# Value spans issued ahead of pooled rows, and the first feed-forward tile ahead of the last attention transposes

## The chip, the cores and the metric

The kernel runs on one core of one Trainium2 chip. A core has five engines with instruction streams of their own: TensorE (PE; its weight loads are listed as PEld), VectorE (DVE), ScalarE (ACT), GpSimd (POOL) and SyncE (SP). They meet through semaphores, and SP asks for all transfers between the chip's memory and the core's. The metric is the device time of one execution in microseconds. Before the change it is 677.82 us, the median of 3 runs (676.64 to 678.1).

## The reference, cut to what matters

Two forms of attention are added, and two feed-forward layers follow. B is 2, H is 8, S is 576, D is 64; the feed-forward works on 1152 tokens of 512 numbers.

```
q_d, k_d, v_d = mean over 4 neighbouring rows of q, k, v
out_up   = repeat(softmax_attention(q_d, k_d, v_d), 4)      # pooled
out_local = softmax_attention(q, k, v, |i - j| < 4)          # a narrow band
x = tokens(out_up + out_local)                               # 1152 x 512
h = x @ w_in                                                 # 512 x 2048
x = (h * sigmoid(h)) @ w_out                                 # 2048 x 512
p = domain_probs / sum(domain_probs)
out = sum over e of p[:, e] * (relu(x @ w1[e]) @ w2[e])      # 4 experts, 512 x 1024 x 512
```

## The kernel before

**Attention** takes the heads in N = 8 pairs. For each pair n there is:

- `scores(n)`: the mask and the banded scores of 18 groups of 32 queries, into the two banks of the local scores (`SLB`, banks 2 and 3). DVE and ACT make the softmax in place, and DVE writes the probabilities `pl` out (line 559, semaphore `pl_ready`).
- `scores_down(n)`: the pooled scores, into `SDB` (banks 4 and 5), whose probabilities are `pd` (line 571, `pd_ready`).
- `turn_p0(n)` and `turn_p1(n)`: transposes of `pl` (line 659) and `pd` (line 664) into banks 0 and 1. ACT copies them out to `plT` and `pdT` (lines 385 to 404).
- `values(n)`: 36 small products with the value windows `v_win` (line 731) and the pooled ones with `vd` (line 738), into banks 6 and 7. ACT copies the pooled part to `up`, and DVE adds both to `xf` (`final`, line 580).

PE's loop runs the steps s = 2 to 7, two to a pass: scores of pair s, p0 of pair s - 1, values of pair s - 2, p1 of pair s - 1. All other engines have a `step(s)` of their own, written out for each s; the order of the calls in it is the order of their streams, and a wait holds up all that stands behind it on its engine.

SP's `step(s)` asks for q, k of pair s + 1 (`load_qk`, 579 KB, which waits until `scores(s - 1)` and the pooling of pair s - 1 are done), for v of pair s (`load_v`, 288 KB, waits for `vd` of pair s - 2) and for the value windows of pair s - 1 (`load_win`, 2 x 216 KB, waits for `values(s - 3)`), and in some steps for a unit of weights (512 KB).

POOL pools q and k of pair s + 1 (lines 298 to 310), v of pair s - 1 (285 and 290), makes `x_low`, the low part of x that is left when ACT has rounded it to `x_hi` (line 314, one call a pair), and the low parts of the early weight units in quarters (line 328).

**Feed-forward.** Every number is split in a high and a low part, and a product is three matmuls: high by high, high by low, low by high. A tile `f` of the first layer is 12 matmuls of 128 x 384 (`in1`, line 752) into bank `HB + f % 4` (banks 4 to 7); ACT applies SiLU twice, once rounded as `g_hi` and once in place (457, 459), and DVE takes `g_lo` as the difference (596). The second layer adds tile after tile up in banks 0 to 3 (`out1`, line 798). Tile 0 works on 384 tokens of the first batch, so on x of the pairs 0 to 3. From here on PE has nothing to wait for until the end.

The end of attention stands behind PE's loop (lines 781 to 788) and has p0, values and p1 that are left over, with tiles 0 and 1 put between them:

```python
            turn_p0(N - 1, 1)
            values(N - 2, 0, N // 2 - 1)
            pe.wait_ge(xlo_done, XHALF)
            pe.wait_ge(pd_ready, N)
            in1(0, 0)
            turn_p1(N - 1, 1)
            in1(0, 1)
            values(N - 1, 1, N // 2 - 1)
```

Of the kernel before, what the change touches and what calls it, by code (L numbers as in the profile page):

```python
# [6 lines left out]
F32 = mybir.dt.float32  # L7
# [4 lines left out]
ACT = mybir.ActivationFunctionType  # L12
# [7 lines left out]
GB = 4  # L20
# [5 lines left out]
def program(nc, qk, vw, vr, w, probs, out, dims):  # L26
# [16 lines left out]
    N = B * PAIRS  # L43
    NB = 384
# [13 lines left out]
    with ExitStack() as ctx:  # L58
# [18 lines left out]
        g_hi = sb("g_hi", [P, GB, NB], F32R)  # L77
        g_lo = sb("g_lo", [P, GB, NB], F32R)
# [3 lines left out]
        tick = sb("tick", [P, 4])  # L82
# [32 lines left out]
        ps = ctx.enter_context(nc.psum_tensor("ps", [P, 8, 512], F32))  # L115
        TB, SLB, SDB, OUTB = 0, 2, 4, 6
        ACCB, HB = 0, 4
# [8 lines left out]
        tick_set = sem("tick_set")  # L126
# [16 lines left out]
        pl_ready = sem("pl_ready")  # L143
# [5 lines left out]
        pd_ready = sem("pd_ready")  # L149
# [4 lines left out]
        xlo_done = sem("xlo_done")  # L154
# [18 lines left out]
        def stage(n, do):  # L173
            if 0 <= n < N:
                do(n)
# [4 lines left out]
        def x_of(x, n):  # L180
            return x[:, n % KT, (n // KT) * S:(n // KT) * S + S]

        def tile1(blk, f):
            return blk * FT1 + f

# [16 lines left out]
        @block.sync  # L202
        def _(sp):
            def load_qk(n):
                if n >= 2:
                    sp.wait_ge(s_full, n - 1)
                    sp.wait_ge(qkd_ready, 2 * n - 2)
                sp.dma_start(qk_raw[:, n % 2, :], qk[n]).then_inc(qk_in[n % 2], 16)

            def load_v(n):  # L210
                if n >= 2:
                    sp.wait_ge(vd_ready, n - 1)
                sp.dma_start(v_raw[:, n % 2, :, :, :].rearrange("p a r d -> p (a r d)"), vr[n])\
                    .then_inc(v_in[n % 2], 16)

            def load_win(n):
                if n >= 2:
                    sp.wait_ge(pv_done, n - 1)
                for h in range(2):
                    sp.dma_start(v_win[HS * h:HS * h + ROWS, n % 2, :, :].rearrange("p g d -> p (g d)"), vw[n, h])\  # L220
                        .then_inc(vw_in[n % 2], 16)

            def load_unit(slot, src):
                sp.dma_start(w_raw[:, slot, :], src).then_inc(raw_in[slot], 16)

            def early_unit(u):
                if u >= RAW:
                    sp.wait_ge(w_ready, u - RAW + 1)
                load_unit(u % RAW, w[u])

            def step(s):
                stage(s + 1, load_qk)
                stage(s, load_v)
                stage(s - 1, load_win)
                if s in (0, 1):
                    early_unit(s)
                if s in (4, 6):
                    early_unit(s // 2)
                if s == 3:
                    sp.dma_start(pr[:, :, :].rearrange("p t e -> p (t e)"), probs).then_inc(pr_in, 16)  # L240

            load_qk(0)
            for s in range(N + 1):
                step(s)
            with sp.Fori(2, (FT1 + E * FT2) // RAW) as i:
                for s in range(RAW):
                    u = i * RAW

                    sp.wait_ge(w_ready, u + s - RAW + 1)
                    load_unit(s, w[bass.ds(u + s, 1)].rearrange("o p n -> p (o n)"))  # L250
            with sp.Fori(0, T // P) as t:

                sp.wait_ge(out_done, t + (E * (T // P) + 1))
                sp.dma_start(out_v[bass.ds(t, 1)].rearrange("o p d -> p (o d)"),
                             o_acc[:, bass.ds(t, 1), :].rearrange("p o d -> p (o d)")).then_inc(pr_in, 16)
            sp.wait_ge(pr_in, 16 * (1 + T // P))

        @block.gpsimd
        def _(pool):
# [71 lines left out]

            def step(s):
                stage(s + 1, down_qk)
                stage(s - 1, down_v)
                if s - 4 in range(XHALF):
                    x_low(s - 4)
                if s - 1 in EARLY:
                    low_quarters(EARLY[s - 1])
# [28 lines left out]
        def _(act):  # L367
# [63 lines left out]
                copy(x_of(x_hi, n), xf[:, n, :]).then_inc(xhi_done, 1)  # L431

            def step(s):
                if s == N + 1:
                    hidden1(0, 0)
                stage(s - 2, evac_p1)
                stage(s - 2, evac_pd)
                stage(s - 1, evac_p0)
                stage(s, exp_local)
                stage(s, exp_down)  # L440
                if s == N:
                    act.wait_ge(tick_set, 1)
                    act.activation(tick[:, 3:4], tick[:, 0:1], ACT.Silu)
                if s == N + 1:
                    hidden1(1, 1)
                stage(s - 2, evac_up)
                if s - 3 in range(XHALF):
                    x_high(s - 3)
                if s in EARLY:
                    split_hi(EARLY[s])  # L450

            def hidden1(t, f):
                act.wait_ge(h_full, t + 1)
                if not isinstance(t, int) or t >= GB:
                    act.wait_ge(l2_done, t - GB + 1)
                h = ps[:, HB + f % 4, 0:NB]
                act.activation(g_hi[:, f % GB, :], h, ACT.Silu).then_inc(ghi_done, 1)
                act.wait_ge(ghi_done, t + 1)
                act.activation(h, h, ACT.Silu).then_inc(silu_done, 1)  # L459
# [45 lines left out]
        def _(dve):  # L505
# [77 lines left out]
            def step(s):  # L583
                stage(s, max_local)
                stage(s, sub_max)
                stage(s, max_down)
                stage(s, norm_local)
                stage(s, norm_down)
                stage(s - 2, final)
                if s == N:  # L590
                    hidden1(0, 0)

            def hidden1(t, f):

                dve.wait_ge(silu_done, t + 1)
                dve.tensor_tensor(g_lo[:, f % GB, :], ps[:, HB + f % 4, 0:NB], g_hi[:, f % GB, :].bitcast(F32),  # L596
                                  ALU.subtract).then_inc(g_ready, 1)

            dve.wait_ge(band_set, 2)
# [53 lines left out]
        def _(pe):  # L653
# [13 lines left out]
            def turn_p0(n, par):  # L667
                pe.wait_ge(pl_ready, n + 1)
                if par == 0 and isinstance(n, int) and n == 0:
                    pe.wait_ge(zeroed, 3)  # L670
                else:
                    pe.wait_ge(pd_out, n)
                for t in range(GT - 1):
                    ins = turn_local(par, 0, t * P, t)
                ins.then_inc(p0_turned, 1)

            def turn_p1(n, par):
                if not (isinstance(n, int) and n == 0):
                    pe.wait_ge(p1_out, n)
                turn_local(par, 1, 0, GT - 1)  # L680
                pe.wait_ge(pd_ready, n + 1)
                for i in range(5):
                    ins = turn_down(par, 1, P + i * HQ, i)
                ins.then_inc(p1_turned, 1)
                pe.wait_ge(p0_out, n + 1)
                for i in range(3):
                    ins = turn_down(par, 0, i * HQ, 5 + i)
                ins.then_inc(pd_turned, 1)
# [54 lines left out]
            def layer_in(t, blk, f, w_hi, w_lo, u):  # L743

                pe.wait_ge(w_ready, u + 1)
                pe.wait_ge(g_ready, t + (CREDIT - 3))
                dst = ps[:, HB + f % 4, 0:NB]
                at = bass.ds(blk * NB, NB)
                for kt in range(KT):
                    c = slice(kt * P, (kt + 1) * P)  # L750
                    for i, (w, x) in enumerate(((w_hi, x_hi), (w_hi, x_lo), (w_lo, x_hi))):
                        ins = pe.matmul(dst, w[:, f % HALF, c], x[:, kt, at],  # L752
                                        start=(kt == 0 and i == 0), stop=(kt == KT - 1 and i == 2))
                ins.then_inc(h_full, 1)

            def in1(blk, f):
                layer_in(tile1(blk, f), blk, f, *areas[f // HALF], f)
# [15 lines left out]
            with pe.Fori(1, N // 2) as i:  # L773
                for par in range(2):
                    s = i * 2 + par
                    scores(s, par, i)
                    scores_down(s)
                    turn_p0(s - 1, 1 - par)
                    values(s - 2, par, i - 1)
                    turn_p1(s - 1, 1 - par)  # L780
            turn_p0(N - 1, 1)
            values(N - 2, 0, N // 2 - 1)
            pe.wait_ge(xlo_done, XHALF)
            pe.wait_ge(pd_ready, N)
            in1(0, 0)
            turn_p1(N - 1, 1)
            in1(0, 1)
            values(N - 1, 1, N // 2 - 1)
# [100 lines left out]
```

## Time and profile before

| | before |
|---|---|
| median of 3 runs | 677.82 us |
| span of the profiled execution | 675.2 us |
| PE busy | 662.9 us, 98% of the span |
| chain that ended last, share of PE | 95% |
| DVE, ACT, POOL busy | 23%, 27%, 24% |
| DMA issues | qk 579 KB, window 2 x 216 KB, v 288 KB, weight unit 512 KB |

The span goes from the first to the last instruction of one profiled execution, and all times in rows count from its start. The time of a run holds what lies around the span too; the two are 2.6 us apart here. Columns of a timeline row are the start, the length, the engine, the line, the operation with the names that it writes and reads, and in brackets how long the engine was idle before it and what ended that. The granted clock is that of TensorE, as a share of 2.4 GHz.

### The profile page before, as it was taken

How to read it: one execution, taken by the hardware profiler on the slowest of the kernel's cores; microseconds unless marked ns; L12 is line 12 of the kernel's file. 1: busy time of each engine (PE TensorE's matmuls, PEld its weight loads, DVE VectorE, ACT ScalarE, POOL GpSimd, SP SyncE). 2: the span in 40 equal slices, each digit the busy share in tenths (PEclk: the TensorE clock that was granted, in tenths of full speed). 3: DMA queues.
4: the chain of work that ended last, by engine and by line, in shares of the span. 5: the costliest groups of instructions: out<-in, count | busy, mean ns of one | idle time of the engine just before them, and what ended most of it. 6: DMA issues, size and time to landing. Idle time of an engine off the chain costs nothing.

```text
span 675.2 us, 11883 instructions
## 1 busy us (share of the span) xinstructions
PE 662.9 (98%) x4641; PEld 614.8 (91%) x4641; DVE 156.4 (23%) x292; ACT 182.3 (27%) x385; POOL 164.3 (24%) x127
## 2 busy tenths in 40 slices
PE   8898999999999999999999999999999999999997
PEld 6777999999999999989898989898989898989996
DVE  5665301121112111212121212212121212121211
ACT  4555535232223244431010331010421010101010
POOL 5877476400000055550000550000550000000000
PEclk9888999999999999999999999999999999999999
DMA  8785234100000023340000240000320000010101
GB/s 263 181 203 146 95 108 142 63 1 1 0 1 0 0 94 124 108 143 31 0 0 0 93 147 10 0 0 0 115 72 0 0 0 0 0 39 7 47 0 47
DMA packets 11222, 38.49 MB, mean 57 GB/s; under 512 B 1536, under 2 KB 1536, under 8 KB 11200
## 3 DMA queue, kind: packets, MB, share of 16 engines
q1 hardware_dynamic: 11200, 38.19, 18.4%
q8 instruction: 15, 0.25, 0.1%
q14 instruction: 7, 0.06, 0.0%
HBM read 35.83 MB, written 2.36 MB: 57 GB/s over the span
## 4 chain that ended last, share of the span: by engine, by line
PE 95%; POOL 2%; issue 1%; DMA 1%; DVE 1%; ACT 0%; SPq 0%; DVEq 0%; POOLq 0%
PE ps L752 45%; PE ps L814 29%; PE ps L798 15%; PE ps L731 1%; PE ps L697 1%; PE ps L704 1%; DMA v_win<-vw 1%; PE ps L718 1%; PE ps L738 1%; PE ps L659 1%; PE ps L656 1%; POOL v L285 0%; PE ps L664 0%; POOL wa_lo L328 0%; PE ps L714 0%
## 5 line engine op out<-in xcount | busy, mean ns | idle before, releaser
L464 ACT ACTIVATE g_hi<-ps 128x384 fp32r<-128x384 f32 x96 | 47.1, 491 | 302.4 <-PE ps L752 302.4
L618 DVE SCALAR_TENSOR_TENSOR g_lo<-ps,g_hi 128x384 fp32r<-128x384 f32 x96 | 53.5, 558 | 270.5 <-ACT g_hi L464 270.5
L321 POOL TENSOR_TENSOR wa_lo<-w_raw,wa_hi 128x1024 f32 x20 | 48.0, 2402 | 214.4 <-ACT wa_hi L369 214.2
L752 PE MATMUL ps<-x_hi,wa_hi 128*128 (+1 forms) x288 | 97.6, 339 | 0.0
L752 PE MATMUL ps<-x_hi,wa_lo 128*128 (+1 forms) x288 | 97.4, 338 | 0.0
L752 PE MATMUL ps<-x_lo,wa_hi 128*128 (+1 forms) x288 | 97.2, 338 | 0.0
L752 PE MATMUL ps<-x_hi,wb_hi 128*128 (+1 forms) x288 | 96.9, 336 | 0.0
L752 PE MATMUL ps<-x_lo,wb_hi 128*128 (+1 forms) x288 | 96.9, 336 | 0.0
L752 PE MATMUL ps<-x_hi,wb_lo 128*128 (+1 forms) x288 | 96.8, 336 | 0.0
L321 POOL TENSOR_TENSOR wb_lo<-w_raw,wb_hi 128x1024 f32 x24 | 57.4, 2401 | 104.2 <-ACT wb_hi L369 103.9
L596 DVE TENSOR_TENSOR g_lo<-ps,g_hi 128x384 fp32r<-128x384 f32 x48 | 26.8, 558 | 155.1 <-ACT ps L459 155.1
L814 PE MATMUL ps<-wa_hi,g_lo 128*128 128x512 f32 x144 | 56.8, 394 | 0.0
L814 PE MATMUL ps<-wb_hi,g_lo 128*128 128x512 f32 x144 | 56.7, 394 | 0.0
L814 PE MATMUL ps<-wa_lo,g_hi 128*128 128x512 f32 x144 | 56.7, 394 | 0.0
L752 PEld LDWEIGHTS ps<-x_hi,wa_hi 128*128 128x128 f32 x288 | 54.6, 190 | 1.9 <-issue 0.4
L814 PE MATMUL ps<-wb_lo,g_hi 128*128 128x512 f32 x144 | 56.4, 391 | 0.0
L814 PE MATMUL ps<-wb_hi,g_hi 128*128 128x512 f32 x144 | 56.3, 391 | 0.0
L752 PEld LDWEIGHTS ps<-x_lo,wa_hi 128*128 128x128 f32 x288 | 54.6, 190 | 1.5
L814 PE MATMUL ps<-wa_hi,g_hi 128*128 128x512 f32 x144 | 56.0, 389 | 0.0
L752 PEld LDWEIGHTS ps<-x_lo,wb_hi 128*128 128x128 f32 x288 | 54.0, 188 | 1.6
L752 PEld LDWEIGHTS ps<-x_hi,wb_hi 128*128 128x128 f32 x288 | 54.0, 188 | 1.4
L752 PEld LDWEIGHTS ps<-x_hi,wa_lo 128*128 128x128 f32 x288 | 54.6, 190 | 0.0
(101 smaller groups left out, 920.6 us busy)
## 6 DMA issues: line engine op xcount, KB each, us to landing
w_raw<-w SPq DMA_DIRECT2D x48, 512.0 KB, 3.4
qk_raw<-qk SPq DMA_DIRECT2D x8, 579.0 KB, 5.5
v_win<-vw SPq DMA_DIRECT2D x16, 216.0 KB, 5.1
v_raw<-vr SPq DMA_DIRECT2D x8, 288.0 KB
out<-o_acc SPq DMA_DIRECT2D x9, 256.0 KB, 2.0
pr<-probs SPq DMA_DIRECT2D x1, 18.0 KB, 4.7
```

The costliest lines, as they stand in the source:

```text
L321: pool.tensor_tensor(lo[:, at, :].rearrange("p o n -> p (o n)"), w_raw[:, s, :], hi[:, at, :].rearrange("p o n -> p (o n)").bitcast(F32), ...
L464: act.activation(g_hi[:, f % GB, :], ps[:, HB + f % 4, 0:NB], ACT.Relu).then_inc(relu_done, 1)
L596: dve.tensor_tensor(g_lo[:, f % GB, :], ps[:, HB + f % 4, 0:NB], g_hi[:, f % GB, :].bitcast(F32), ALU.subtract).then_inc(g_ready, 1)
L618: dve.scalar_tensor_tensor(out=g_lo[:, f % GB, :], in0=ps[:, HB + f % 4, 0:NB], scalar=0.0, in1=g_hi[:, f % GB, :].bitcast(F32), op0=ALU.m ...
L656: pe.transpose(ps[:, OUTB, 0:P], ident[:, :], ident[:, :])
L659: return pe.transpose(ps[0:PW, TB + bank, at:at + P], pl[:, par, t, :, :].rearrange("p h j -> p (h j)")[:, 0:PW], ident[:, :])
L697: pe.matmul(ps[:, SLB + h, 0:LC], ident[:, :], mask[:, :, :].rearrange("p t j -> p (t j)"), start=True, stop=False, skip_group_check=True)
L704: ins = pe.matmul(ps[GQ * c:GQ * c + GQ, SLB + (h ^ g % 2), at:at + W], qk_raw[rows, par, GQ * g:GQ * g + GQ], qk_raw[rows, par, S + GQ * ...
L718: ins = pe.matmul(ps[0:HQ, SDB + h, half * SD:half * SD + SD], qd[rows, half * HQ:half * HQ + HQ], kd[rows, :], start=True, stop=True)
L752: ins = pe.matmul(dst, w[:, f % HALF, c], x[:, kt, at], start=(kt == 0 and i == 0), stop=(kt == KT - 1 and i == 2))
L798: ins = pe.matmul(ps[:, ACCB + j, 0:NB], w[:, f % HALF, c], g[:, f % GB, :], start=(f == 0 and i == 0), stop=(f == FT1 - 1 and i == 2))
L814: ins = pe.matmul(ps[:, ACCB + j, 0:DM], g[:, f % GB, c], w[:, f % HALF, KT * P:UNIT], start=(f == 0 and i == 0), stop=(f == FT2 - 1 and i ...
```

## The change

Five engines get another order; no operation is added.

- SP: in each step the value windows of pair s - 1 are asked for ahead of v of pair s.
- PE: tile 0 (`in1(0, 0)`) goes from behind the values of pair 6 to the place directly behind the loop, ahead of p0 of pair 7.
- Tile 0 is put in bank `SLB`, the first bank of the local scores, instead of `HB`. PE waits for `pl_ready` of all pairs ahead of it instead of `pd_ready`.
- POOL: x_low of pair 3 is made ahead of the pooling of v of pair 6 instead of behind it.
- ACT: the first SiLU, whose job is to load that function's table, goes ahead of the copy of p0 of pair 7; SiLU of tile 0 goes ahead of the `up` of pair 6. DVE: `g_lo` of tile 0 goes ahead of xf of pair 6.

```diff
+        def h_bank(t, f):
+            return SLB if isinstance(t, int) and t == 0 else HB + f % 4
...
                 stage(s + 1, load_qk)
+                stage(s - 1, load_win)
                 stage(s, load_v)
-                stage(s - 1, load_win)
...
                 stage(s + 1, down_qk)
+                if s == N - 1:
+                    x_low(XHALF - 1)
                 stage(s - 1, down_v)
-                if s - 4 in range(XHALF):
+                if s - 4 in range(XHALF - 1):
                     x_low(s - 4)
...
-                if s == N + 1:
-                    hidden1(0, 0)
                 stage(s - 2, evac_p1)
                 stage(s - 2, evac_pd)
+                if s == N:
+                    act.wait_ge(tick_set, 1)
+                    act.activation(tick[:, 3:4], tick[:, 0:1], ACT.Silu)
                 stage(s - 1, evac_p0)
                 stage(s, exp_local)
                 stage(s, exp_down)
                 if s == N:
-                    act.wait_ge(tick_set, 1)
-                    act.activation(tick[:, 3:4], tick[:, 0:1], ACT.Silu)
+                    hidden1(0, 0)
...
-                stage(s - 2, final)
                 if s == N:
                     hidden1(0, 0)
+                stage(s - 2, final)
...
-                dst = ps[:, HB + f % 4, 0:NB]
+                dst = ps[:, h_bank(t, f), 0:NB]
...
+            pe.wait_ge(xlo_done, XHALF)
+            pe.wait_ge(pl_ready, N)
+            in1(0, 0)
             turn_p0(N - 1, 1)
             values(N - 2, 0, N // 2 - 1)
-            pe.wait_ge(xlo_done, XHALF)
-            pe.wait_ge(pd_ready, N)
-            in1(0, 0)
             turn_p1(N - 1, 1)
             in1(0, 1)
```

On PE, behind the loop over the pairs, stands before the change (659 is p0, 727 to 738 are values, 752 is a tile):

```order
L773 COMPARE_AND_BRANCH
L659 MATMUL ps<-ident,pl 102x128 x4
L727 MATMUL ps<-ident 128x128
L731 MATMUL ps<-plT,v_win 64x32 x36
L738 MATMUL ps<-pdT,vd 64x144 x4
L752 MATMUL ps<-x_hi,wa_hi 128x384
```

and with it, from the last three of tile 0's twelve matmuls on, in the changed kernel's line numbers (757 a tile, 664 p0 and p1, 732 to 743 values, 669 p1):

```order
L757 MATMUL ps<-x_hi,wa_hi 128x384
L757 MATMUL ps<-x_lo,wa_hi 128x384
L757 MATMUL ps<-x_hi,wa_lo 128x384
L664 MATMUL ps<-ident,pl 102x128 x4
L732 MATMUL ps<-ident 128x128
L736 MATMUL ps<-plT,v_win 64x32 x36
L743 MATMUL ps<-pdT,vd 64x144 x4
L664 MATMUL ps<-ident,pl 102x128
L669 MATMUL ps<-ident,pd 72x72 x8
```

The whole of tile 0 moved over p0 and values.

On SP, the last steps of attention read before the change (208 is q and k, 213 is v, 220 the two halves of a window, 224 a weight unit):

```order
L208 DMA qk_raw<-qk 128x1158 [waits qkd_ready,s_full]
L213 DMA v_raw<-vr 72x1024 [waits vd_ready]
L220 DMA v_win<-vw 48x1152 [waits pv_done]
L220 DMA v_win<-vw 48x1152
L224 DMA w_raw<-w 128x1024 [waits w_ready]
L213 DMA v_raw<-vr 72x1024 [waits vd_ready]
L220 DMA v_win<-vw 48x1152 [waits pv_done]
```

and with it (211 q and k, 223 the window, 216 v, 227 the weight unit):

```order
L211 DMA qk_raw<-qk 128x1158 [waits qkd_ready,s_full]
L223 DMA v_win<-vw 48x1152 [waits pv_done]
L223 DMA v_win<-vw 48x1152
L216 DMA v_raw<-vr 72x1024 [waits vd_ready]
L227 DMA w_raw<-w 128x1024 [waits w_ready]
L223 DMA v_win<-vw 48x1152 [waits pv_done]
```

Each window moved over the v that stood ahead of it, and over that v's wait for `vd_ready`.

On POOL, the pieces behind the pooling of q and k of pair 7 were (285 and 290 v, 314 x_low):

```order
L285 TENSOR_TENSOR v<-v_raw 72x512
L290 TENSOR_TENSOR vd<-v 72x256
L314 TENSOR_TENSOR x_lo<-xf,x_hi 128x576
L285 TENSOR_TENSOR v<-v_raw 72x512
L290 TENSOR_TENSOR vd<-v 72x256
L314 TENSOR_TENSOR x_lo<-xf,x_hi 128x576
```

and are (288 and 293 v, 317 x_low, two pairs in a row):

```order
L288 TENSOR_TENSOR v<-v_raw 72x512
L293 TENSOR_TENSOR vd<-v 72x256
L317 TENSOR_TENSOR x_lo<-xf,x_hi 128x576 x2
L288 TENSOR_TENSOR v<-v_raw 72x512
L293 TENSOR_TENSOR vd<-v 72x256
```

The x_low of pair 3 moved over the v of pair 6.

## Rows read from the trace of the kernel before

**Rows 1.** Stretches: us, busy us (count) of PE, PEld, DVE, ACT, POOL; clock; DMA.

```profile
28.00:38.20 10.20, 10.20 (x183) 8.11 (x181) 5.81 (x13) 4.19 (x16) 7.14 (x12) 0.50 0.77 200
62.10:68.90 6.80, 6.80 (x89) 6.23 (x83) 0.76 (x1) 1.41 (x3) 2.92 (x5) 0.50 0.22 63
```

**Rows 2.** Chain that ended last, 0 to 80: start us, us, what.

```profile
24.29 2.26 issue
54.93 0.73 POOL vd L290
56.41 4.95 DMA v_win<-vw
```

**Rows 3.** PE timeline, starts of steps 3, 5: start us, us, line, operation [idle].

```profile
22.68 0.91 PE L697 MATMUL ps<-mask,ident 128*128 128x190 f32 x4
40.94 0.91 PE L697 MATMUL ps<-mask,ident 128*128 128x190 f32 x4
```

**Rows 4.** PE timeline, step 7 and the end of attention.

```profile
52.68 0.91 PE L697 MATMUL ps<-mask,ident 128*128 128x190 f32 x4
59.52 0.62 PE L659 MATMUL ps<-ident,pl 128*102 128x128 f32 x4 [0.96 <-ACT pdT L369]
61.61 0.30 PE L727 MATMUL ps<-ident 128*128 128x128 f32 x1 [1.48 <-DMA v_win<-vw]
68.89 0.31 PE L659 MATMUL ps<-ident,pl 128*102 128x128 f32 x1
69.50 0.42 PE L752 MATMUL ps<-x_hi,wa_hi 128*128 128x384 f32 x1
71.69 0.27 PE L727 MATMUL ps<-ident 128*128 128x128 f32 x1
73.72 0.45 PE L798 MATMUL ps<-g_hi,wa_hi 128*128 128x384 f32 x1
```

**Rows 5.** POOL timeline: start us, us, line, operation [idle].

```profile
25.86 0.65 POOL L298 TENSOR_TENSOR q<-qk_raw 128x288 f32<-128x288 f32 x1
48.59 2.78 POOL L328 TENSOR_TENSOR wa_lo<-w_raw,wa_hi 128x256 fp32r<-128x256 f32 x4
51.33 0.67 POOL L298 TENSOR_TENSOR q<-qk_raw 128x288 f32<-128x288 f32 x1
53.58 1.27 POOL L285 TENSOR_TENSOR v<-v_raw 72x512 f32<-72x512 f32 x1
55.61 1.41 POOL L314 TENSOR_TENSOR x_lo<-xf,x_hi 128x576 fp32r<-128x576 f32 x1
56.98 1.26 POOL L285 TENSOR_TENSOR v<-v_raw 72x512 f32<-72x512 f32 x1
```

**Rows 6.** DVE and ACT timelines at the end of attention.

```profile
57.96 0.56 DVE L559 TENSOR_TENSOR pl<-ps,rr 128x380 f32<-128x380 f32 x1
70.15 0.56 DVE L596 TENSOR_TENSOR g_lo<-ps,g_hi 128x384 fp32r<-128x384 f32 x1 [4.08 <-ACT ps L459]
60.78 1.28 ACT L443 ACT_TABLE_LOAD   x1
```

**Rows 7.** DMA packets, MB, share by queue: 16.8:16.9, 20.3:23.7, 23.7:23.8.

```profile
q8 instruction: 1, 0.02, 66.5%
q1 hardware_dynamic: 193, 0.74, 100.8%
q8 instruction: 1, 0.02, 68.8%
```

**Rows 8.** DMA issues, 17.6:19.1: times, KB each, us to landing.

```profile
v_win<-vw SPq DMA_DIRECT2D x2, 216.0 KB, 5.1
qk_raw<-qk SPq DMA_DIRECT2D x1, 579.0 KB, 6.4
```

**Rows 9.** DMA packets, MB, share by queue: 63.3:63.4, then 72.1:72.3.

```profile
q8 instruction: 1, 0.02, 67.9%
q8 instruction: 1, 0.02, 41.6%
```

More of the change, by code:

```diff
@@ L455, in hidden1 @@
                     act.wait_ge(l2_done, t - GB + 1)
-                h = ps[:, HB + f % 4, 0:NB]
+                h = ps[:, h_bank(t, f), 0:NB]
                 act.activation(g_hi[:, f % GB, :], h, ACT.Silu).then_inc(ghi_done, 1)
@@ L588, in step @@
                 stage(s, norm_down)
-                stage(s - 2, final)
                 if s == N:
                     hidden1(0, 0)
+                stage(s - 2, final)
             def hidden1(t, f):
                 dve.wait_ge(silu_done, t + 1)
-                dve.tensor_tensor(g_lo[:, f % GB, :], ps[:, HB + f % 4, 0:NB], g_hi[:, f % GB, :].bitcast(F32),
+                dve.tensor_tensor(g_lo[:, f % GB, :], ps[:, h_bank(t, f), 0:NB], g_hi[:, f % GB, :].bitcast(F32),
                                   ALU.subtract).then_inc(g_ready, 1)
```

## The prediction

> **What bounds the kernel now.** I read the page first: PE is busy for 98% of the span and holds 95% of the chain, so only time in which PE idles or runs slowly counts. The stretches by clock come second: TensorE's granted clock is 0.50, its lower level of 1.2 GHz, from 28.0 to 38.2 and from 62.1 to 68.9 [rows 1], in attention and at its end. The chain of waits, third, says what went ahead of each [rows 2]: at 24.29 PE stands for 2.26 us for nothing that the profile can name ("issue"); at 54.93 the chain runs over POOL's vd, and at 56.41 over 4.95 us of a value window's transfer, before it is back on PE. The PE timeline sizes the two losses.
>
> Loss one: steps 3 and 4 go from 22.68 to 40.94 [rows 3], 18.26 us; steps 5 and 6, from there to 52.68 [rows 4], take 11.74, or 5.87 each. That is 6.52 lost: 2.26 of stall and 4.26 of lower clock.
>
> Loss two: behind step 7 PE waits 0.96 for pdT and 1.48 for the window of pair 6; the values of pair 6 and tile 0 then take from 61.61 to 68.89, 7.28 us, mostly at the lower clock. The same work for pair 7 and tile 1 is 73.72 - 71.69 = 2.03 and 71.69 - 69.50 = 2.19, together 4.22 [rows 4]. That is 0.96 + 1.48 + 3.06 = 5.50 lost.
>
> **The change part by part.** No operation is added or taken away; pieces change places on every engine.
>
> *End of attention.* PE goes from step 7 straight to tile 0, then p0 of pair 7, values 6, p1 of pair 7, tile 1, values 7, first output tile. Tile 0 now needs pl of pair 7 instead of pd, because its bank is one of the local scores. PE ends step 7 at 59.52 - 0.96 = 58.56 [rows 4]. Tile 0 also needs x_low of pair 3: POOL ends x_low of pair 2 at 56.98, where v of pair 6 starts today; x_low of pair 3 takes that place for 56.98 - 55.61 = 1.37 and is done at 58.35 [rows 5]. DVE has written pl by 57.96 + 0.56 = 58.52 [rows 6]. So tile 0 can start at about 58.6. The vd of pair 6 slips by 1.37, to 60.4, and is wanted at the end of values 6, after 62. From the start of tile 0 the list costs 2.19 (tile) + 0.61 (p0: 59.52 to the next wait, at 60.13) + 2.03 + 0.61 (p1: 68.89 to 69.50) + 2.19 + 2.03 = 9.66 [rows 4], if nothing waits and the clock stays up.
>
> What hides the rest: the table load on ACT, 1.28 us [rows 6], now goes ahead of p0's copy and lies beside tile 0's 2.19; uncovered it would cost its 1.28. SiLU and g_lo of tile 0 now stand ahead of `up` and xf of pair 6 on ACT and DVE. From tile 0's end to g_lo's end they took 70.15 + 0.56 - 68.89 = 1.82 [rows 4, 6], and p0's copy goes in between; p0 and values 6 last 2.64 behind tile 0. If they ran over, xf of pair 6 is not wanted before values 7, p1 and tile 1 (2.80) later. The first output tile therefore starts at 58.6 + 9.66 = 68.26 instead of 73.72 [rows 4]: 5.46 gained.
>
> *Window loads ahead of pooled rows.* SP now asks for a window as soon as the values that free its buffer are done, and for v behind it. The window of pair 6 went out at 56, behind v, which waited for vd (54.93 + 0.73) [rows 2]. The values that free it are those of pair 4, a step of 5.87 ahead of pair 5's, which end before step 7's p1: 58.56 - 0.61 - 5.87 = 52.1. Issued then, with 4.95 to land, it is in by 57.1: the wait of 1.48 goes. v queues behind the window, 2 us at most (below), and its sums are wanted a step later: hidden.
>
> The larger effect is in the first pass of the loop. The stall ends 2.8 us after a packet on the instruction queue (0.25 MB in 15 packets on the page, 16 KB each) starts, at 23.7; that queue moved nothing from 20.3 to 23.7, while the data queue took all engines' time for 0.74 MB [rows 7]. I read it as PE's code standing behind data: the window of pair 1 (2 x 216 KB) and the q, k of pair 4, which took 6.4 us to land [rows 8]. After the change that window goes out straight behind q, k of pair 3, before v of pair 2 is asked for. At 0.74 MB in 3.4 us, 432 KB are 2.0 us; the packet would start near 21.7 and PE resume near 24.5: a stall of 0.2. But the window then lies nearer to the packet before, which starts at 16.8 [rows 7]. PE did not wait for that code, so it wanted it no earlier than 16.8 + 2.8 = 19.6, and 2.0 later costs between 0 and 2.0. Together 0.2 to 2.2 of stall against 2.26; I take about 1, the middle, and no stretch at 1.2 GHz behind it: the two on record came after 2.26 and after 2.44 (0.96 and 1.48) of idling.
>
> A rule of the Trainium skill weighs against this: "DMA: Bandwidth & Descriptors", section on queues, rings and completion order, has each DMA engine take turns between its queues, one packet of descriptors at a time, so that code would wait for one packet, whatever is queued behind it. By that the order of loads changes nothing and only the 5.46 is left; the 3.4 us without a code packet speak for more than one turn.
>
> If the clock stays up, what is late next is POOL. From 25.86 it has work without a gap: q, k pooling 2.25 (51.33 to 53.58), v 2.03 (to 55.61), x_low 1.37, the quarters of a weight unit 2.74 (48.59 to 51.33) [rows 5]. Up to the pooling of pair 7 stand three poolings, three v, two x_low and two units: 6.75 + 6.09 + 2.74 + 5.48 = 21.06, so 46.92, where POOL is at 51.33 today. It has 4.41 to give, and x_low of pair 3 ends at 58.35 - 4.41 = 53.94. PE by itself: 22.68 and five steps of 5.87 make 52.03, plus the stall of about 1. The pooled k of pair 7 is ready at 46.92 + 2.25 = 49.17, 3.01 into a step 7 begun at 46.16, which starts with 0.91 for the mask [rows 4]; PE waits at most 2.1 for it, less what the stall took. Either way PE ends between 53 and 54.2. I take 54.0 for tile 0.
>
> *Sum.* The first output tile starts at 54.0 + 9.66 = 63.66, against 73.72: 10.06 gained. From there PE runs without a wait today; the weight units hang on `up` of pair 7 and move with it. The profiled span is 675.2 and the median of the runs 677.82, so 2.6 lie around it, which the change doesn't touch: 677.82 - 10.06 = 667.8. With 0 to 2 more of stall or wait the case's own range is 666.3 to 669.8.
>
> **The rivals.**
> - *Code keeps its place whatever the order of loads.* The engine that carries it serves some data first, window or not, and the packet starts at 23.7 again. Stall and low clock stay, and the end of attention alone gains: 677.82 - 5.46 = 672.4. For it: nothing in the trace shows which data stood ahead; against: 3.4 us are longer than one load. (It is also what the rule above would give.) A half case, a stall near 2 and a shorter stretch at 1.2 GHz, ends at 670 to 672.
> - *The change doesn't bring tile 0 forward.* Something else holds it as long as PE waited before, 677.8. It needs tile 0 at 64; pl and x_low are there at 58.5 [rows 5, 6].
> - *Slower: code late at the end of attention.* A code packet starts at 63.3, the next at 72.1 to 72.3, 0.5 us into values 7 [rows 9, 4], where PE doesn't wait; so it has the first one's code by then. The same pieces stand ahead of that point after the change, and it comes 5.46 earlier, at 66.7; the window of pair 7 and weight unit 4, which fill the queue there, go out no more than a little earlier. Code late costs from a packet start after 66.7 - 2.8 = 63.9 on. Kept as long as the one at 23.7, it brings 2.26 of stall and, as there, 10.2 us at half the clock [rows 1], 5.1 lost in dense matmuls: 677.82 - 5.46 + 7.36 = 679.7. Against it: 63.3 was behind the same loads, and none is added.
>
> **How the numbers follow.** Forecast 0.62 (667.8); half case 0.06; code keeps its place 0.20 (672.4); nothing gained 0.05; slower 0.07. Within 0.2%, 1.4 us, a measurement of this kernel can't tell a change from none. Faster: 0.62 + 0.06 + 0.20 = 0.88; same 0.05; slower 0.07. The range goes from the forecast's low end to just past the second case, 666.0 to 673.0, and leaves out the last two and the tails.
>
> **What would show it.** Right: granted clock 1.00 from 17 to 69; an "issue" wait on PE under 2 us in all; no wait for v_win; tile 0 directly behind step 7, near 54; POOL without a gap from 26 to 54; the first output tile near 63.7. Wrong: an "issue" wait of 2 us or more in step 2 or 3 with 0.50 behind it (tile 0 then near 58.6, the output tile near 68.3), or one inside values 7.

## The result, and the profile after

| | before | after |
|---|---|---|
| median of 4 runs each | 677.93 us (676.64 to 678.1) | 670.89 us (668.42 to 671.78) |
| ratio, 95% interval | | 0.9887 [0.9869, 0.9904] |
| span of the profiled execution | 675.2 us | 666.5 us |
| first output tile starts | 73.72 us [rows 4] | 64.99 us |

A fourth run of the kernel before has joined the three of the first table. The change is faster by 7.0 us in the medians and by 8.7 us between the two profiled executions; 10.1 was forecast. From the first output tile on the two profiles have the same length: 675.2 - 73.72 = 601.48 and 666.5 - 64.99 = 601.51. All of the gain lies ahead of that point. The execution profiled after the change is the run of 668.42, the quickest of the four; the others come up again below.

Line numbers of the changed kernel are about 5 higher: 702 is the mask of the scores, 709 the banded scores, 719 the pooled scores, 664 p0 and the first transpose of p1, 732 to 743 values, 757 a tile of the first layer, 803 the output, 301 POOL's q, 317 its x_low, 374 ACT's copies.

Stretches of attention after the change (columns as in [rows 1]: the stretch, its length, busy time of PE, PEld, DVE, ACT, POOL, the granted clock, the DMA share, GB/s):

```profile
28.00:38.20 10.20, 9.79 (x281) 7.60 (x281) 9.02 (x22) 7.25 (x29) 9.74 (x15) 1.00 0.81 246
62.10:68.90 6.80, 6.80 (x109) 6.33 (x109) 3.37 (x5) 3.66 (x7) 4.63 (x5) 1.00 0.25 80
```

These are the two stretches that ran at 1.2 GHz before [rows 1]. Both are at 2.4 GHz now, and in the first the same 10.2 us hold 281 matmuls where they held 183.

PE's timeline after, from step 3 to the end of attention:

```profile
22.20 0.86 PE L702 MATMUL ps<-mask,ident 128*128 128x190 f32 x4
24.92 0.27 PE L709 MATMUL ps<-qk_raw 64*32 64x38 f32 x7 [1.17 <-issue]
35.25 0.91 PE L702 MATMUL ps<-mask,ident 128*128 128x190 f32 x4
38.91 0.62 PE L664 MATMUL ps<-ident,pl 128*102 128x128 f32 x4 [1.08 <-ACT pdT L374]
48.11 0.91 PE L702 MATMUL ps<-mask,ident 128*128 128x190 f32 x4
50.74 0.33 PE L719 MATMUL ps<-ident 128*128 128x128 f32 x1 [0.96 <-POOL kd L313]
55.50 0.44 PE L757 MATMUL ps<-x_hi,wa_hi 128*128 128x384 f32 x1 [0.52 <-POOL x_lo L317]
62.97 0.27 PE L732 MATMUL ps<-ident 128*128 128x128 f32 x1
64.99 0.45 PE L803 MATMUL ps<-g_hi,wa_hi 128*128 128x384 f32 x1
```

The stall without a named cause is 1.17 instead of 2.26. The waits for pdT and the value window behind step 7 [rows 4] are gone. Tile 0 starts at 55.50, after a wait of 0.52 for x_low. In their place stand 1.08 for pdT in step 5 and 0.96 for POOL's pooled k in step 7.

The chain of waits that ended last, after (start, length, what):

```profile
17.42 2.84 issue
20.30 0.68 POOL q L301
...
54.04 1.42 POOL x_lo L317
55.50 2.35 PE ps L757 x12
```

From 20.30 to 55.46 every named piece of this chain is POOL's. Before, PE's stall, vd and the transfer of a value window stood in it [rows 2]. POOL is the new bound ahead of tile 0.

POOL's timeline after:

```profile
20.30 0.67 POOL L301 TENSOR_TENSOR q<-qk_raw 128x288 f32<-128x288 f32 x1 [2.88 <-DMA qk_raw<-qk]
27.33 0.66 POOL L301 TENSOR_TENSOR q<-qk_raw 128x288 f32<-128x288 f32 x1
48.39 0.66 POOL L301 TENSOR_TENSOR q<-qk_raw 128x288 f32<-128x288 f32 x1
52.67 2.77 POOL L317 TENSOR_TENSOR x_lo<-xf,x_hi 128x576 fp32r<-128x576 f32 x2
```

The second row answers to the first of [rows 5]: POOL begins that pooling at 27.33, where it began at 25.86. The first row says why: q of pair 3 waited 2.88 for its transfer. Before the change that row stood at 18.83:

```profile
18.83 0.67 POOL L298 TENSOR_TENSOR q<-qk_raw 128x288 f32<-128x288 f32 x1 [1.57 <-DMA qk_raw<-qk]
```

The loads behind it, asked for from 11 to 13.5 (times, KB each, us to landing), before and then after:

```profile
qk_raw<-qk SPq DMA_DIRECT2D x1, 579.0 KB, 6.1
```

```profile
qk_raw<-qk SPq DMA_DIRECT2D x1, 579.0 KB, 8.2
v_win<-vw SPq DMA_DIRECT2D x2, 216.0 KB, 7.2
```

Before, the q, k of pair 3 were alone in that stretch; the window of pair 1 was asked for later, at 17.66 [rows 8]. DMA packets after, 18.5 to 21.9 and then 21.9 to 22.0 (packets, MB, share, as in [rows 7]):

```profile
q1 hardware_dynamic: 184, 0.73, 79.3%
q8 instruction: 1, 0.02, 91.3%
```

The code packet that started at 23.7 before now starts at 21.9, and in the 3.4 us ahead of it the engines are no longer full (79.3% where it was 100.8%).

### The profile page after: what moved, and what is told of

It reads as the page before. It is cut to its first block, busy times and chain, and to the rows that moved or that the text cites. A ratio compares the mean times of both kernels' runs of the same rounds, so it can differ in the third digit from the quotient of the medians.

```text
span 666.5 us, 11883 instructions
## 1 busy us (share of the span) xinstructions
PE 655.1 (98%) x4641; PEld 608.2 (91%) x4641; DVE 156.3 (23%) x292; ACT 182.4 (27%) x385; POOL 164.4 (25%) x127
## 3 DMA queue, kind: packets, MB, share of 16 engines
q1 hardware_dynamic: 11200, 38.19, 18.2%
## 4 chain that ended last, share of the span: by engine, by line
PE 92%; POOL 5%; issue 2%; DVE 0%; DVEq 0%; POOLq 0%
PE ps L757 45%; PE ps L819 30%; PE ps L803 15%; POOL v L288 1%; POOL wa_lo L331 1%; POOL k L310 1%; POOL vd L293 1%; POOL x_lo L317 1%; POOL q L301 1%; PE ps L661 1%; POOL qd L306 0%; PE ps L736 0%; POOL kd L313 0%; PE ps L702 0%; PE ps L743 0%
```

## The experiments

Theory: PE's code for the stalled place comes late because its packet stands behind data, so the place of the window of pair 1 decides the stall, and the stall decides the clock behind it. Rival: the code packet comes when it comes, whatever the order of loads, and only the end of attention gains. The runs share the kernel before as their base, with medians of 678.0 to 678.5.

### One half alone: e1_sp_only and e2_tile_only

The first is the kernel before with the new order on SP alone:

```diff
                 stage(s + 1, load_qk)
+                stage(s - 1, load_win)
                 stage(s, load_v)
-                stage(s - 1, load_win)
```

> Only the order on SP is changed (windows ahead of v in every step); PE, POOL, ACT and DVE keep the order of before. Theory (code stands behind data in the first loop pass, its shorter wait keeps the clock up, then POOL decides): the issue wait is about 1.2 us as in the changed kernel, the granted clock stays 1.00 to the end of attention, and the first output tile starts 0.5 to 1.0 us later than there, since tile 0 then waits for the values of pair 6 anyway: 671 to 672, a gain of 6 to 7 of the 7 measured. Rival (the end of attention is what gained, code keeps its place): the loop is as before with 2.26 of issue wait and 0.50 behind it, only the wait of 1.48 for the window goes: 675 to 676.5.

The second is the changed kernel with those lines put back.

> Everything of the change but the order on SP, which is as before. Theory: the first loop pass is as before (issue wait near 2.3, clock 0.50 behind it), tile 0 starts near 58.6 directly behind step 7 and the first output tile near 68.3; a gain of 5.5: 672.4. Then the two halves of the change would give 5.5 and 6.5 alone, and 7.0 together: they overlap. Rival (the halves are independent, the order on SP gives 1.5): also near 672.4, but with the first run of this set near 676, so the two are read together.

e1: 673.20 (671.24 to 677.21), ratio 0.9929 [0.9902, 0.9956]. e2: 674.11 (671.59 to 677.52), 0.9937 [0.9912, 0.9962]. Both gain 1 to 2 us less than was expected, and their runs lie 6 us apart; the two profiles are of runs quicker than the median (672.38 and 672.09). PE's timeline of e1:

```profile
20.62 0.82 PE L731 MATMUL ps<-plT,v_win 38*64 38x32 f32 x41 [0.32 <-issue]
55.96 0.62 PE L659 MATMUL ps<-ident,pl 128*102 128x128 f32 x4 [0.97 <-ACT pdT L369]
59.63 0.69 PE L752 MATMUL ps<-x_hi,wa_hi 128*128 128x384 f32 x1
68.97 0.45 PE L798 MATMUL ps<-g_hi,wa_hi 128*128 128x384 f32 x1
```

With SP's order alone the stall is 0.32, in values of pair 1, and the clock 1.00 up to 57.9; then the old end of attention takes a part back (pdT 0.97, and 0.51 from 57.9 to 64.8). In e2 the stall is 1.99, 0.50 follows from 27.2 to 37.5, and the first output tile starts at 68.42; the prediction's working for the end of attention alone was 68.26. There tile 0 starts at 58.07, and the window of pair 6, still behind v, lands at 61.28 and holds values of pair 6 by 0.68. (The profile names a copy of plT for that wait, but the copy is pair 7's, which these values don't need.) Each half gains 4 to 5 us and both gain 7 to 9: each takes one of the two losses. That speaks against the rival, for which e1 would have gained little ahead of the end. Which of the moves in the second half (tile, bank, x_low, SiLU) are needed was not tried.

### The window of pair 1 alone: e3_win1_only and e4_no_win1

e3 is the kernel before, e4 the changed one; only SP's step 2 differs from its base.

```diff
-                stage(s, load_v)
-                stage(s - 1, load_win)
+                for do in ((load_win, load_v) if s == 2 else (load_v, load_win)):
+                    stage(s - (do is load_win), do)
```

> The kernel before with one edit: in SP's step 2 alone the window of pair 1 is asked for ahead of v of pair 2. Theory: this one move shortens the code's wait; issue wait 0.5 to 1.5 instead of 2.26, clock 1.00 until at least 55; the window of pair 6 still lands behind v and costs about 1 to 1.5 of waiting at the end of attention: 671.5 to 673.5. Rival (code doesn't care which data stand in the queue): same as before, 677.9, with 2.2 of issue wait.

In e4 the two tuples are exchanged, so that v goes first in step 2 alone.

> The changed kernel with one edit: in SP's step 2 alone v of pair 2 is asked for ahead of the window of pair 1, as before. Theory: issue wait back at 2.0 to 2.5 with 0.50 behind it, POOL no longer late, tile 0 near 58.5: 672.4, as the tile order alone. Rival (code doesn't care, the other window moves did it): as the changed kernel, 668.5 to 671.

e4: 671.70 (670.86 to 672.27), 0.9896 [0.9879, 0.9912]. One PE row and one stretch of e4:

```profile
26.50 0.27 PE L709 MATMUL ps<-qk_raw 64*32 64x38 f32 x7 [2.19 <-issue]
```

```profile
28.00:38.30 10.30, 10.30 (x187) 8.04 (x187) 5.76 (x12) 4.37 (x17) 7.35 (x12) 0.50 0.70 191
```

One exchange on SP brings the old stall back at its old place, with the old stretch at 1.2 GHz behind it. The code packet starts at 24.0 again. In the profiles that is the clearest proof of loss one, and it decides against the rival. In time it is worth less than was forecast: the first output tile of e4 starts at 67.90, 2.9 later than after the change, and e4's median lies 0.8 to 2.4 above the three medians of the changed kernel (670.89, and 669.46 and 669.31 below), with ratios whose intervals overlap. Eight of the ten runs of the changed kernel are quicker than e4's quickest.

e3: 676.80 (674.69 to 679.22), 0.9984 [0.9970, 0.9999], where 671.5 to 673.5 was expected: a miss. The profile is of the quickest of its twelve runs. Its stall is gone (0.35), and 28 to 38.2 runs at 1.00. But PE and ACT rows of e3 show:

```profile
40.90 0.62 PE L659 MATMUL ps<-ident,pl 128*102 128x128 f32 x4 [3.15 <-ACT pdT L369]
```

```profile
38.95 1.06 ACT L369 ACTIVATE wa_hi<-w_raw 128x1024 fp32r<-128x1024 f32 x1 [3.17 <-DMA w_raw<-w]
```

PE is quicker and arrives at step 5 before weight unit 2 has landed (38.92; before it landed at 38.71, and ACT came to it at 41.40). ACT stands 3.17 for that unit and makes pdT behind it; PE stands 3.15, and 0.50 follows from 41.8 to 48.6, and again from 62.3 to 65.7 in the old end of attention. So most of the gain of the removed stall can be lost at a wait that the prediction had not listed. The changed kernel has the same wait at 1.08; its ACT row:

```profile
36.95 1.06 ACT L374 ACTIVATE wa_hi<-w_raw 128x1024 fp32r<-128x1024 f32 x1 [1.09 <-DMA w_raw<-w]
```

### The changed kernel again: e5_again and e11_third

No edit.

> The changed kernel again, to see another of its executions and its spread. Its first four runs went from 668.4 to 671.8 with a mean granted clock of 0.998 down to 0.991. Theory: in the slower ones PE runs at 1.2 GHz for a few microseconds behind one of the waits that are left in attention (the issue wait of 1.2, pdT near 38, pooled k near 50); median 670 to 672, and the profile shows either no such stretch, as the first did, or one. Rival: the difference lies elsewhere (the feed-forward or the end), with attention alike.

> The changed kernel a third time, for a profile of one of its slower executions (670 to 672). If it is one, theory: one stretch at 1.2 GHz behind a wait inside attention, and the first output tile later than 65.1 by what it costs (2 to 4 us). If it is a quick one: 65.1 again. Rival: the first output tile at 65.1 and the time lost later.

e5: 669.46 (668.54 to 670.17), 0.9874 [0.9859, 0.9889]. Its profile has no stall and 1.00 throughout, tile 0 at 55.55 and the output at 65.05. e11: 669.31 (two runs), 0.9871 [0.9853, 0.9889]. Its profile differs from the first of the same kernel. PE rows and stretches of e11:

```profile
21.31 0.88 PE L736 MATMUL ps<-plT,v_win 38*64 38x32 f32 x41 [1.60 <-issue]
56.26 0.44 PE L757 MATMUL ps<-x_hi,wa_hi 128*128 128x384 f32 x1 [0.53 <-POOL x_lo L317]
```

```profile
21.90:28.70 6.80, 6.80 (x119) 5.21 (x113) 2.68 (x6) 1.99 (x5) 6.56 (x10) 0.50 0.63 146
28.70:62.00 33.30, 32.49 (x919) 26.73 (x920) 24.99 (x55) 24.33 (x87) 30.52 (x39) 1.00 0.76 201
```

The stall lies one piece of code earlier, in values; the packet before came at 18.4 instead of 17.3 (16.9 in e5). 6.8 us at 1.2 GHz follow. POOL hides most of that: tile 0 still waits 0.53 for x_low and is only 0.76 later. Ten runs of the changed kernel lie between 668.42 and 671.78 with mean granted clocks of 0.991 to 1.00; the two of 0.991 took 671.61 and 671.78, which is what e4 takes, with 0.991 or 0.992 in all five runs and 10.3 us at 0.50 in its profile. An execution so slow was not caught in a profile of the changed kernel; by time and clock it looks like e4's, or like that of e6 below (671.40, 0.991).

### The later waits: e6_unit2_s6 and e7_spread

e6 rounds weight unit 2 on ACT and makes its low part on POOL two steps later; its load stays where it is. e7 also makes unit 1 later and spreads the loads (the lines that ask for them, not shown, go by the table `LOADS`).

```diff
-        EARLY = {1: 0, 2: 1, 4: 2, N: 3}
+        EARLY = {1: 0, 2: 1, 6: 2, N: 3}       # e6
+        EARLY = {1: 0, 4: 1, 6: 2, N: 3}       # e7
+        LOADS = {0: 0, 3: 1, 5: 2, 7: 3}       # e7: step of the load (was 0, 1, 4, 6)
```

> The changed kernel with the split of weight unit 2 moved from step 4 to step 6 on ACT, and so its low quarters from step 5 to step 7 on POOL; its load stays. Theory: in the changed kernel ACT stands 1.1 us for that unit's load, which holds pdT and PE, and POOL's 2.74 for its quarters stand ahead of pooled k of pair 7 and of x_low of pair 3; without both PE has no wait behind the issue wait, tile 0 starts near 53.0 and the first output tile near 62.6 instead of 65.1: 2 to 3 us less than the changed kernel beside it. Rival (the transfers as a whole are the bound by now): windows or q, k come late instead, less than 0.5 us gained.

> The changed kernel with the early weight units loaded in steps 0, 3, 5, 7 instead of 0, 1, 4, 6, and split in steps 1, 4, 6, 8; so the 512 KB of unit 1 no longer stand ahead of q, k of pair 3 and the first windows. Theory (code and q, k stand behind data): the code packets near 17.4 and 22.0 start 1 to 2 us earlier, the issue wait falls under 0.5, and with unit 2 late as well the first output tile starts near 61 to 62; 3 to 4 us less than the changed kernel. Rival: the issue wait stays near 1.2 (code has a delay of its own), and the time is that of the kernel with unit 2 alone late.

e6: 668.69 (668.54 to 671.40), 0.9858 [0.9843, 0.9873]. The wait for pdT is gone. Against e5 the median is 0.8 lower, where 2 to 3 was expected, and the intervals overlap: inconclusive. Its profile is of the slowest of its runs: a stall of 1.49 in values of pair 1, and 0.50 from 22.7 to 29.6 and from 56.9 to 60.3. e7: 667.96 (666.42 to 669.93), 0.9852 [0.9833, 0.9870]. PE row of e7:

```profile
23.84 0.27 PE L708 MATMUL ps<-qk_raw 64*32 64x38 f32 x7 [0.57 <-issue]
```

Without weight unit 1 ahead of them, q and k of pair 3 are pooled from 18.85 on although the window still stands right behind them; tile 0 starts at 53.13 and the output at 62.64. Of e7's edits only unit 1's load can matter before 18.85, so the lateness of POOL is one of crowded loads. The gain is smaller than expected (1.5 against e5 instead of 3 to 4), and the code packets start at 16.7 and 21.4, not 1 to 2 us earlier than after the change.

### Is the stall code? e8_warm20

The kernel before, with 8 more warm-up matmuls ahead of PE's loop:

```diff
-            WARM = (12, 4, 12, 8, 5)
+            WARM = (12, 4, 20, 8, 5)
```

> The kernel before with 8 more warm-up transposes ahead of the scores of pair 1, where PE stands 1.0 us anyway: no more time, but 16 more instructions in PE's code. Theory (the stall at 24.29 is PE out of code at a block's edge, which is a count of instructions): PE stops 8 matmuls sooner, behind 57 instead of 65 of the 72 score matmuls of step 3, for about as long, and the time is that of before within 0.3%. Rival (it waits for data of that place, such as q, k): it stops at the 65th again.

678.04 (675.28 to 679.34), 0.9994 [0.9982, 1.0006]: no difference in time. PE rows at the stall, before and then e8:

```profile
23.52 0.77 PE L704 MATMUL ps<-qk_raw 64*32 64x38 f32 x65
26.55 0.27 PE L704 MATMUL ps<-qk_raw 64*32 64x38 f32 x7 [2.26 <-issue]
```

```profile
23.28 0.70 PE L704 MATMUL ps<-qk_raw 64*32 64x38 f32 x57
25.66 0.30 PE L704 MATMUL ps<-qk_raw 64*32 64x38 f32 x15 [1.68 <-issue]
```

Of the 72 matmuls of one step's banded scores PE now does 57 before it stops, not 65: eight more in front, and it stops exactly eight sooner. The stall's place hangs on PE's stream of instructions and on no tile, load or semaphore. The two places where PE stops in these runs, in values of pair 1 (e1, e6, e10, e11) and in the banded scores of step 3, lie 127 matmuls and as many weight loads apart. The Trainium skill, "Runtime: NRT & Kernel Launch", section on instruction fetch mechanics, says that an engine's instructions are refilled in blocks of 16 KiB; the packets of 0.02 MB on the instruction queue [rows 7] agree.

### POOL's start: e9_win1_wait and e10_win1_wait_unit2

The changed kernel, but the window of pair 1 is asked for only when PE has turned p1 of the first pair; that moves it away from q, k of pair 3, behind which it stood:

```diff
                 if n >= 2:
                     sp.wait_ge(pv_done, n - 1)
+                elif n == 1:
+                    sp.wait_ge(p1_turned, 1)
```

> The changed kernel with one wait more: SP asks for the window of pair 1 only when p1 of pair 0 is done (about 15.3) instead of at 12.5. Theory (the window right behind q, k of pair 3 is what makes their last part land 1.5 us late, 20.2 instead of 18.8, and POOL's chain and tile 0 with it): q of pair 3 starts on POOL at 18.5 to 19.2, the issue wait stays under 1.5, tile 0 starts near 54.0 and the first output tile near 63.6, 1 to 1.5 us less than the changed kernel in a profile without a stretch at 1.2 GHz. Rival (the code packet alone delays that part): q of pair 3 at 20.2 again, nothing gained.

e10 adds e6's line.

> The wait of the run beside it, and the split of weight unit 2 in step 6 instead of 4. Theory: POOL has 2.74 us less ahead of pooled k of pair 7 and starts at 18.8, so only PE is left: tile 0 near 52 to 52.7, first output tile near 61.5 to 62.3; 667 to 668 in the runs without a stretch at 1.2 GHz, level with the kernel with spread units. Rival (something else holds tile 0): first output tile no earlier than 63.6.

e9: 668.33 (666.99 to 670.34), 0.9866 [0.9847, 0.9885]. POOL and PE rows of e9:

```profile
18.79 0.67 POOL L303 TENSOR_TENSOR q<-qk_raw 128x288 f32<-128x288 f32 x1 [1.62 <-DMA qk_raw<-qk]
```

```profile
49.31 0.33 PE L721 MATMUL ps<-ident 128*128 128x128 f32 x1 [1.29 <-POOL kd L315]
54.07 0.44 PE L759 MATMUL ps<-x_hi,wa_hi 128*128 128x384 f32 x1 [0.53 <-POOL x_lo L319]
63.56 0.45 PE L805 MATMUL ps<-g_hi,wa_hi 128*128 128x384 f32 x1
```

With q(3) back at 18.8, tile 0 starts at 54.07 and the output at 63.56: the prediction said 54.0 and 63.66. There is no stall, and the span is 665.1, which is the forecast 675.2 - 10.06; the run is the quickest of e9's four.

e10: 667.03 (666.30 to 670.88), 0.9833 [0.9820, 0.9847], the lowest median of all versions. Its interval lies below those of the changed kernel's three sets, but overlaps with those of e6 and e7. The profile taken is of its slowest run, the one of 670.88. PE row and stretch of e10:

```profile
20.68 0.82 PE L738 MATMUL ps<-plT,v_win 38*64 38x32 f32 x41 [0.61 <-issue]
```

```profile
22.60:36.30 13.70, 13.12 (x263) 10.30 (x261) 6.62 (x14) 5.77 (x20) 13.23 (x21) 0.50 0.72 183
```

POOL's row of e10:

```profile
22.15 0.66 POOL L303 TENSOR_TENSOR q<-qk_raw 128x288 f32<-128x288 f32 x1 [4.20 <-DMA qk_raw<-qk]
```

There q(3) comes at 22.15, although the window is held as in e9 and nothing that differs from e9 has run by then: its loads were late altogether (weight unit 1 took 10.9 to land, against 6.8 in e9). The tile 0 near 52 that was expected is not shown. The other five runs have clocks of 0.999 and 1.00 and take 666.3 to 668.5.

## Why the prediction came out as it did

**Loss one, the code.** Right in its mechanism. The stall fell from 2.26 to 1.17 in the first profile, to none in the second, and in the third (e11) it moved to the packet before, at 1.60. The low clock behind it went in the first two; in e11 it shrank from 10.2 us to 6.8. In the table are the starts of the code packets by profile, in 0.1 us, with PE's stall. "Behind PE's place" is the time from PE's passing the place in values of pair 1 where it stops in e11 (the 32nd of the 72 matmuls; in e8 the 24th) to the packet's start.

| run | window of pair 1 | packet before | packet | behind PE's place | stall at it |
|---|---|---|---|---|---|
| before [rows 2, 7] | behind v | 16.8 | 23.7 | 3.3 | 2.26 |
| e8 | behind v | 16.5 | 23.3 | 3.2 | 1.68 |
| e4 | behind v | 16.1 | 24.0 | 3.5 | 2.19 |
| e2 | behind v | 16.7 | 23.3 | 3.2 | 1.99 |
| after | straight behind q, k | 17.3 | 21.9 | 1.8 | 1.17 |
| e5 | straight behind q, k | 16.9 | 21.5 | 1.5 | none |
| e7 | straight behind q, k | 16.7 | 21.4 | 1.8 | 0.57 |
| e3 | straight behind q, k | 18.1 | 22.2 | 1.4 | 0.35 |
| e1 | straight behind q, k | 17.6 | 22.0 | 1.4 | none, but 0.32 at the packet before |
| e11 | straight behind q, k | 18.4 | 22.6 | 1.4 | none, but 1.60 at the packet before |
| e6 | straight behind q, k | 18.8 | 22.9 | 1.4 | none, but 1.49 at the packet before |
| e9 | held a little | 16.4 | 21.8 | 1.5 | none |
| e10 | held a little | 17.8 | 23.0 | 2.3 | 0.58, and 0.61 at the packet before |

The forecast put the packet "near 21.7". The rival "code keeps its place" (672.4, 0.20) falls with e4 against the changed kernel. The time behind PE's place says it better than the start alone, since PE itself is earlier or later by up to 2 us: 3.2 to 3.5 with the window behind v, 1.4 to 2.3 in the nine other profiles. It also says that data are not all that holds the packet. Before the change the engines were all but idle from 17.0 to 18.2, at 7%, and no code packet came (columns as in [rows 1]):

```profile
17.00:18.20 1.20, 1.20 (x67) 0.98 (x68) 0.79 (x2) 1.20 (x4) 0.27 (x1) 1.00 0.07 27
```

In all thirteen profiles it starts at least 1.4 us behind that place in PE's code; that PE's passing it is what asks for the packet would fit, but no row shows the asking. The rule weighed in the prediction, that of the Trainium skill, "DMA: Bandwidth & Descriptors", section on queues, rings and completion order, doesn't give this by itself: if a code packet waited for one packet of data only, a different order of loads would not change that time from 3.5 us (e4) to between 1.4 and 1.8 (the changed kernel's three profiles). Which data hold it is not shown.

**"The window then lies nearer to the packet before, costs between 0 and 2.0."** The bounds were right, the use of them was not: I took one middle value, about 1, and no low clock. That the first profile has 1.17 is partly luck, since two more of the same kernel have none and 1.60. In e11 and e6 the packet before came at 18.4 and 18.8, and PE stood 1.60 and 1.49 with 6.8 us at 1.2 GHz behind it. The reason given for no low clock, that the two on record came after 2.26 and 2.44 of idling, did not hold. It is a cost of some executions, and it moves the median, not the quickest run.

**"From 25.86 it has work without a gap."** This step failed. The length was right: from 25.86 to 53.94 is 28.08 by the sum, from 27.33 to 55.44 is 28.11 in the trace. The start was taken over from before, and it slid by 1.47, because q, k of pair 3 land later with the window straight behind them (8.2 instead of 6.1). I had counted the moved load against the code packet and not against the load just ahead of it. Over the profiles q(3) is pooled from 18.3 to 19.0 with the window behind v (before, e2, e4, e8: 18.83, 18.58, 18.32, 18.97), from 20.2 to 21.0 with it straight behind (after, e1, e3, e5, e6, e11), and at 18.79 in e9, where the forecast's times come out to 0.1. The window is not the only cause: e7 has it straight behind without weight unit 1 ahead, and is at 18.85; e10 holds it as e9 does, and is at 22.15.

**PE's own way to tile 0.** The wait for pooled k, "at most 2.1", was 0.96. Missing was ACT's wait for weight unit 2, 1.09, which reaches PE as 1.08. PE ended step 7 at 55.50 - 0.52 = 54.98 with 1.17 + 1.08 + 0.96 of waiting, so POOL's 55.46 decides by half a microsecond. The wait for unit 2 cost nothing more here, but most of the gain in e3.

**End of attention.** Right. From tile 0 to the first output tile take 64.99 - 55.50 = 9.49 against 9.66; nothing waits in it, the window of pair 6 is there, and the table load lies beside tile 0, which runs from 55.50 to 57.69:

```profile
55.81 1.28 ACT L443 ACT_TABLE_LOAD   x1
```

The slower rival did not come. Its place, 0.5 us into values of pair 7, is now at 63.5, so the packet for it had to start after 60.7 to cost anything; it started at 59.2 (the next at 63.3), and values of pair 7 run without a wait (62.97 to 64.99 is 2.02).

**The sum.** The forecast's span is 675.2 - 10.06 = 665.1; the profile has 666.5, 1.4 more: 1.50 at tile 0 less 0.17 in the list. The rest of the 3.1 us between 667.8 and 670.89 is that the median lies 4.4 above this span, where the forecast kept the 2.6 of before: 1.7 more. A run lies 1.9 above its own span (668.42 - 666.5), so the profile after is of a run 2.5 quicker than the median (with the same 1.9, the one before was of a run 0.7 quicker, which the 2.6 took in); the three others have clocks of 0.991, 0.991 and 0.995 where it has 0.998. That these had a stall with a stretch at 1.2 GHz behind it is read from time and clock, not seen. The median of 670.89 lies above the forecast's own range (666.3 to 669.8) and where the half case was put, 670 to 672 with a chance of 0.06; the range of 666.0 to 673.0 holds it because it was stretched over the second case. The later sets have medians of 669.46 and 669.31, inside the forecast's own range. That range's low end has no term: the sum with 0 to 2 more of stall or wait goes from 667.8 to 669.8. Of the 4.60 that the forecast added for loss one (10.06 - 5.46), e4 against the change shows 2.91 at the first output tile; 1.50 of the difference is tile 0's lateness.

**Still open:** what asks for a code packet and which data hold it, what makes the earlier code packet start at 17 in one execution and at 18.5 in another of the same kernel, and what the profile of an ordinary execution of e10 looks like.

## What to carry to other kernels

A wait with no named cause on a nearly always busy engine may be its code: add a few instructions ahead of it, and see whether it moves by as many. When a load is moved forward, charge it first to the load that it now stands right behind, and follow the engine that waits for that one. When a stall is removed, list what every engine is due next, weight loads too, since a kernel that is early by 5 us meets loads that used to be in time.

## What the runs showed of the hardware

- A code packet of 0.02 MB started at 24.0 in e4 and at 21.9, 21.5 and 22.6 in three profiles of the changed kernel, which differs in the order of two data loads of one step. Where PE had stalled for a packet, it resumed 2.3 to 3.0 us after the packet's start (26.55 - 23.7, 24.92 - 21.9, 26.50 - 24.0, 21.31 - 18.4, 21.61 - 18.8 in e6; the least is 25.66 - 23.3 in e8).
- A stall of PE can cost more by the clock behind it than by itself: before, 4.26 on top of 2.26. The stall's length alone didn't decide it: 1.17 was followed by 1.00 (after), 1.49 and 1.60 by 0.50 (e6, e11), and in e10 0.50 began at 22.6 behind a wait of 0.61.
- The same kernel, profiled three times, had its stall at one code packet (1.17), at none, and at the packet before (1.60).
